# w1 first, w2 by column halves, and the stores on ScalarE's queue in a fused attention and soft-MoE kernel

## The edit

All eight stages of w1 are now loaded and multiplied before any of w2, with the hidden values of the two groups in separate PSUM banks and separate places of SBUF. The combine coefficients are turned between the w1 products of the second group. w2 is laid out in two halves of 256 columns; four stages (two of each group) hold one half. After the first half's stages its slot outputs are spread, and after one further stage the first 256 columns of all 24 tiles are combined, copied and stored; the second half follows after the last stage. A PSUM bank holds two tiles of 256 columns. The stores are issued by ScalarE: three of 1 MB for the first half and six of 512 KB for the second. The output tensor has the layout (half, partition, tile, 256 columns), and the host puts it in order. SyncE issues loads only. New semaphores are declared accordingly.

```diff
         hr = g[:, 2, 0:FE]
-        hT = g[:, 2, FE:2 * FE].rearrange("p (a b) -> p a b", b=P)
+        hT = [g[:, 2, FE:2 * FE].rearrange("p (a b) -> p a b", b=P), gT[:, 8:16, :]]
...
                  for i, row in enumerate(spots)]
-        o_all = nc.alloc_sbuf_tensor_at("o_all", [P, N, DM], f32, offset=in_hi)
+        HC = DM // 2
+        PAIRS = N // 2
+        o_place = [nc.alloc_sbuf_tensor_at("o_a", [P, 8, 2 * HC], f32, offset=in_wout),
+                   nc.alloc_sbuf_tensor_at("o_b", [P, 4, 2 * HC], f32, offset=tmp_places[2]),
+                   nc.alloc_sbuf_tensor_at("o_c", [P, 12, 2 * HC], f32, offset=in_att)]
+
+        def o_out(ch, j):
+            if ch:
+                return o_place[2][:, j, :]
+            return o_place[0][:, j, :] if j < 8 else o_place[1][:, j - 8, :]
...
-        o_bank = [hb[:, 0, :], hb[:, 1, :], at[:, 0, :], at[:, 1, :], at[:, 2, :], gb[:, :], mb[:, :], sl[:, :]]
+        o_bank = [[at[:, 0, :], at[:, 1, :], gb[:, :]], [at[:, 2, :], sl[:, :], at[:, 0, :], at[:, 1, :], gb[:, :]]]
+        h_banks = [hb[:, 0:2, :], at[:, 0:2, :]]
+        y_bank = [[at[:, 2, :], sl[:, :]], [hb[:, 0, :], hb[:, 1, :]]]
...
+        STORES = ((0, 0, 4), (0, 4, 4), (0, 8, 4)) + tuple((1, 2 * k, 2) for k in range(6))
         block = ctx.enter_context(nc.Block())
...
                 dst = place[stage % SLOTS][c][:, :]
-                src = (w1, w2)[stage % 8 // 4][4 * (stage // 8) + c, stage % 4]
+                i = stage - 8
+                src = w1[4 * (stage // 4) + c, stage % 4] if i < 0 else w2[i // 4, 4 * (i // 2 % 2) + c, i % 2]
                 if part is not None:
...
-            ov = out.rearrange("(n p) d -> p n d", p=P)
-            for o in range(N // 2):
-                sp.wait_ge(o_dve, o + 1)
-                sp.wait_ge(o_act, o + 1)
-                sp.dma_start(ov[:, 2 * o:2 * o + 2, :], o_all[:, 2 * o:2 * o + 2, :]).then_inc(stored, 16)
-            sp.wait_ge(stored, 16 * (N // 2))
-
...
-            for grp in range(2):
-                if grp:
-                    pe.wait_ge(relu_dve, 1)
-                    pe.wait_ge(relu_act, 1)
-                for kd in range(KD):
-                    stage = 8 * grp + kd
-                    pe.wait_ge(stage_ready[stage % SLOTS], 64 * (stage // SLOTS + 1))
-                    for half in range(2):
-                        for c in range(4):
-                            i = mm(hb[NS * c:NS * c + NS, half, :], siT[:, kd, :],
-                                   place[stage % SLOTS][c][:, 512 * half:512 * half + 512], start=kd == 0, stop=kd == KD - 1)
-                    i.then_inc(stage_used, 1)
-                if grp:
-                    pe.wait_ge(hT_sb, 2)
-                pe.wait_ge(relu_dve, grp + 1)
-                for ft in range(FET):
-                    if ft == FET // 2:
-                        pe.wait_ge(relu_act, grp + 1)
-                    i = transpose(at[:, ft // 4, (ft % 4) * P:(ft % 4) * P + P], hr[:, ft * P:ft * P + P])
-                    if ft % 4 == 3:
-                        i.then_inc(hT_psum, 1)
-                for ft in range(FET):
-                    if ft % 4 == 0:
-                        pe.wait_ge(hT_sb, 2 * grp + 1 + ft // 4)
-                    stage = 8 * grp + 4 + ft // 2
-                    if ft % 2 == 0:
-                        pe.wait_ge(stage_ready[stage % SLOTS], 64 * (stage // SLOTS + 1))
-                    elif stage == 15:
+            def expert_hidden(grp, kd):
+                stage = 4 * grp + kd
+                pe.wait_ge(stage_ready[stage], 64)
+                for half in range(2):
+                    for c in range(4):
+                        i = mm(h_banks[grp][NS * c:NS * c + NS, half, :], siT[:, kd, :],
+                               place[stage][c][:, 512 * half:512 * half + 512], start=kd == 0, stop=kd == KD - 1)
+                i.then_inc(stage_used, 1)
+
+            def expert_turns(grp):
+                for half in range(2):
+                    pe.wait_ge((relu_dve, relu_act)[half], grp + 1)
+                    if grp:
+                        pe.wait_ge((cT_act, cT_dve)[half], N // 8)
+                    for j in range(4):
+                        ft = 4 * half + j
+                        i = transpose((gb, mb)[half][:, j * P:j * P + P], hr[:, ft * P:ft * P + P])
+                    i.then_inc(hT_psum, 1)
+
+            def combine_turns():
+                pe.wait_ge(comb_step, 8)
+                for j in range(N // 4):
+                    if j < 2:
+                        pe.wait_ge((hT_act, hT_dve)[j], 1)
+                    else:
+                        pe.wait_ge((cT_act, cT_dve)[j % 2], j // 2)
+                    for m in range(4):
+                        x = c_hl[:, 4 * j + m, :, :].rearrange("p a b -> p (a b)")
+                        for r in (slice(0, 2 * NS), slice(2 * NS, 4 * NS)):
+                            i = mm((gb, mb)[j % 2][r, m * P:m * P + P], x, ident[:, :], start=True, stop=True)
+                    i.then_inc(cT_psum, 1)
+
+            def expert_out(stage):
+                ch, grp, fth = (stage - 8) // 4, (stage - 8) // 2 % 2, stage % 2
+                cs = slice(HC * ch, HC * ch + HC)
+                pe.wait_ge(stage_ready[stage % SLOTS], 64 * (stage // SLOTS + 1))
+                for j in range(4):
+                    ft = 4 * fth + j
+                    if ch == 0 and j == 0:
+                        pe.wait_ge((hT_act, hT_dve)[fth], grp + 1)
+                    if stage == 15 and j == 2:
                         pe.wait_ge(last_ready, 64)
                     for c in range(4):
-                        w = place[stage % SLOTS][c][:, :].rearrange("p (a n) -> p a n", n=DM)
-                        i = mm((at[:, 2, :], sl)[grp][NS * c:NS * c + NS, :], hT[:, ft, NS * c:NS * c + NS],
-                               w[:, ft % 2, :], start=ft == 0, stop=ft == FET - 1)
-                    if ft % 2:
-                        i.then_inc(stage_used, 1)
-                if grp == 0:
-                    pe.wait_ge(comb_step, 8)
-                    for j in range(N // 4):
-                        if j >= 2:
-                            pe.wait_ge(cT_dve if j % 2 else cT_act, j // 2)
-                        for m in range(4):
-                            x = c_hl[:, 4 * j + m, :, :].rearrange("p a b -> p (a b)")
-                            for r in (slice(0, 2 * NS), slice(2 * NS, 4 * NS)):
-                                i = mm((gb, mb)[j % 2][r, m * P:m * P + P], x, ident[:, :], start=True, stop=True)
-                        i.then_inc(cT_psum, 1)
-
-            pe.wait_ge(y_sb, 2)
-            pe.wait_ge(cT_dve, N // 8)
-            mm(mb[:, :], srep[:, :], so, start=True, stop=True).then_inc(rep_psum, 1)
-
-            pe.wait_ge(cT_act, N // 8)
-            pe.wait_ge(s4_act, 1)
-            pe.wait_ge(s4_dve, 2)
-            for n in range(N):
-                if n >= 8:
-                    pe.wait_ge(o_act if n % 2 else o_dve, n // 2 - 3)
-                mm(o_bank[n % 8], cT4[:, n, :], s4[:, :], start=True, stop=True).then_inc(o_psums, 1)
+                        i = mm(y_bank[ch][grp][NS * c:NS * c + NS, 0:HC], hT[grp][:, ft, NS * c:NS * c + NS],
+                               place[stage % SLOTS][c][:, HC * j:HC * j + HC], start=ft == 0, stop=ft == FET - 1)
+                i.then_inc(stage_used, 1)
+
+            def slot_rows(ch):
+                cs = slice(HC * ch, HC * ch + HC)
+                pe.wait_ge(y_sb, 2 * ch + 2)
+                pe.wait_ge(hT_dve, 2)
+                mm(mb[:, cs], srep[:, :], so[:, cs], start=True, stop=True).then_inc(rep_psum, 1)
+
+            def combine(ch):
+                cs = slice(HC * ch, HC * ch + HC)
+                pe.wait_ge(s4_act, ch + 1)
+                pe.wait_ge(s4_dve, 2 * ch + 2)
+                if ch == 0:
+                    pe.wait_ge(hT_act, 2)
+                for j in range(PAIRS):
+                    q = PAIRS * ch + (j - len(o_bank[ch]) if j >= len(o_bank[ch]) else -1)
+                    if q >= 1:
+                        pe.wait_ge((o_dve, o_act)[q % 2], q // 2 + 1)
+                        pe.wait_ge((o_act, o_dve)[q % 2], (q + 1) // 2)
+                    elif q == 0:
+                        pe.wait_ge(o_dve, 1)
+                    for m in range(2):
+                        i = mm(o_bank[ch][j % len(o_bank[ch])][:, HC * m:HC * m + HC], cT4[:, 2 * j + m, :], s4[:, cs],
+                               start=True, stop=True)
+                    i.then_inc(o_psums, 1)
+
+            for kd in range(KD):
+                expert_hidden(0, kd)
+            expert_hidden(1, 0)
+            expert_turns(0)
+            expert_hidden(1, 1)
+            combine_turns()
+            expert_hidden(1, 2)
+            expert_hidden(1, 3)
+            expert_turns(1)
+            for stage in range(8, 13):
+                expert_out(stage)
+            slot_rows(0)
+            expert_out(13)
+            combine(0)
```

(88 more changed lines are left out.)

## The computation

```python
def _attn_ref(q, k, v, mem_k, mem_v):          # chunks of 32 rows, context 16 left, 8 right, 8 memory keys
    ...
        a = np.exp(scores)
        a = a / (np.sum(a, axis=-1, keepdims=True) + 1e-09)
        out[:, :, c_start:c_end] = np.matmul(a, v_full)

def _moe_ref(x, w_in, w_out, a, b):            # x 3072x512, w_in 512x2048, w_out 2048x512
    h = x @ w_in
    h2 = h * h
    h3 = h2 * h
    P = a[0] + a[1] * h + a[2] * h2 + a[3] * h3
    Q = 1.0 + np.abs(b[0]) * np.abs(h) + np.abs(b[1]) * h2
    g = P / (Q + 1e-06)
    return (g @ w_out).astype(np.float32)

def _moe2_ref(x, phi, w1, w2):                 # 8 experts, 4 slots each, w1 512x1024, w2 1024x512 per expert
    logits = x @ phi
    d = logits - logits.max(0, keepdims=True)
    d = np.exp(d)
    d /= d.sum(0, keepdims=True) + 1e-09
    slot_input = (d.T @ x).reshape(E, S_per_e, D)
    for e in range(E):
        h = np.maximum(slot_input[e] @ w1[e], 0.0)
        slot_out[e] = h @ w2[e]
    slot_out = slot_out.reshape(n_slots, D)
    c = logits - logits.max(1, keepdims=True)
    c = np.exp(c)
    c /= c.sum(1, keepdims=True) + 1e-09
    return (c @ slot_out).astype(np.float32)
```

## Where the time went without the edit

| what | value |
| --- | --- |
| time, median of 3 runs | 564.64 us (564.57 to 565.42) |
| profiled execution, its own time | 565.67 us |
| profiled execution, its span | 563.8 us |
| PE (TensorE) busy | 519.8 us, 92% of the span |
| DVE (VectorE) busy | 443.6 us, 79% |
| ACT (ScalarE) busy | 409.9 us, 73% |
| read from HBM / written | 77.99 MB / 6.29 MB |
| weight stage loads | 60 of 512 KB, median 8.2 us from issue to landing, and 8 halves |
| output stores | 12 of 512 KB, median 5.3 us from issue to landing |
| mean granted TensorE clock | 0.973 of full speed |

### Profiler output for the unedited kernel

One profiled execution on the slowest core, in us unless ns is written; L12 is line 12 of the kernel. 1 busy time (PEld: TensorE's weight loads), 2 busy tenths in 40 slices (PEclk: granted clock), 3 DMA queues, 4 the chain that ended last, 5 costly groups with the idle time before them and its releaser, 6 DMA issues.

```text
span 563.8 us, 15480 instructions
## 1 busy us (share of the span) xinstructions
PE 519.8 (92%) x6406; PEld 375.5 (67%) x6406; DVE 443.6 (79%) x821; ACT 409.9 (73%) x776; POOL 0.2 (0%) x4
## 2 busy tenths in 40 slices
PE   2889999999999999999999999999999997789770
PEld 1657877877787778777877787778777875235230
DVE  2898888999899889998998899989988996502051
ACT  2776888888888888888888888888888887111131
POOL 0000000000000000000000000000000000000000
PEclk9999999999999999999999999999999998699976
DMA  8950683113202220222113211221120479989939
GB/s 349 424 214 2 232 331 96 34 63 96 95 25 73 96 95 24 74 96 95 26 72 96 95 26 72 96 95 36 62 96 2 152 248 409 359 309 412 404 114 355
DMA packets 25365, 85.28 MB, mean 151 GB/s; under 512 B 2640, under 2 KB 2768, under 8 KB 23760
## 3 DMA queue, kind: packets, MB, share of 16 engines
q1 hardware_dynamic: 25152, 84.09, 40.5%
q10 hardware_dynamic: 144, 0.20, 0.1%
HBM read 77.99 MB, written 6.29 MB: 149 GB/s over the span
## 4 chain that ended last, share of the span: by engine, by line
PE 83%; DVE 6%; SPq 3%; DMA 3%; issue 2%; ACT 1%; DVEq 0%; ACTq 0%
PE hb L389 17%; PE hb L391 15%; PE hb L390 15%; PE gb L328 9%; PE sl L437 4%; PE mb L413 4%; PE at L328 4%; SPq L246 3%; PE at L366 3%; PE at L342 3%; DMA place<-w 2%; PE mb L428 1%; PE hb L570 1%; PE sl L552 1%; PE mb L421 1%
## 5 line engine op out<-in xcount | busy, mean ns | idle before, releaser
L389 PE MATMUL hb<-w_hi,x_hi 128*128 128x512 f32 x384 | 163.1, 425 | 1.8 <-DVE x_lo L838 1.8
L391 PE MATMUL hb<-w_hi,x_lo 128*128 128x512 f32 x384 | 152.4, 397 | 0.0
L390 PE MATMUL hb<-w_lo,x_hi 128*128 128x512 f32 x384 | 151.9, 396 | 0.0
L389 PEld LDWEIGHTS hb<-w_hi,x_hi 128*128 128x128 f32 x384 | 72.9, 190 | 33.5 <-issue 18.4
L391 PEld LDWEIGHTS hb<-w_hi,x_lo 128*128 128x128 f32 x384 | 72.5, 189 | 17.0
L847 DVE SCALAR_TENSOR_TENSOR qq<-h,bm,ab 128x512 f32<-128x512 f32 x96 | 71.8, 748 | 12.7 <-ACT h L653 12.7
L390 PEld LDWEIGHTS hb<-w_lo,x_hi 128*128 128x128 f32 x384 | 73.1, 190 | 12.1
L651 ACT ACTIVATE hs<-hb 128x512 f32<-128x512 f32 x96 | 56.6, 589 | 30.1 <-PE hb L391 30.0
L658 ACT ACTIVATE qq<-qq,cq 128x512 f32<-128x512 f32 x96 | 69.8, 728 | 10.4 <-DVE qq L847 10.3
L852 DVE SCALAR_TENSOR_TENSOR tt<-tt,cst,hs 128x512 f32<-128x512 f32 x96 | 72.2, 752 | 3.4
L862 DVE SCALAR_TENSOR_TENSOR g<-tt,cst,qq 128x512 f32<-128x512 f32 x96 | 71.5, 746 | 2.0
(11 more groups left out here) (136 smaller groups left out, 546.8 us busy)
## 6 DMA issues: line engine op xcount, KB each, us to landing
place<-w SPq DMA_DIRECT2D x60, 512.0 KB, 8.2
v_in<-v_windows SPq DMA_DIRECT2D x24, 520.0 KB, 5.2
kw<-k_windows SPq DMA_DIRECT2D x24, 512.0 KB, 4.8
qT<-q_t SPq DMA_DIRECT2D x24, 256.0 KB, 3.1
out_dram<-o_all SPq DMA_DIRECT2D x12, 512.0 KB, 5.3
wout<-w_out_t SPq DMA_DIRECT2D x4, 1024.0 KB, 20.6
wout<-w_out SPq DMA_DIRECT2D x4, 1024.0 KB, 10.0
g<-w_in SPq DMA_DIRECT2D x3, 1024.0 KB, 9.2
```

The source lines that it names most:

```text
L389: mm(o, x_hi[:, p, xs], w_hi[:, f, kd, :], start=kd == 0, stop=False)
L390: mm(o, x_hi[:, p, xs], w_lo[:, f, kd, :], start=False, stop=False)
L391: i = mm(o, x_lo[:, p, xs], w_hi[:, f, kd, :], start=False, stop=kd == KD - 1)
```

## Forecast, written ahead of the run

Bound first by transfers, then by a dependent chain: 538.0 (last weights) + 4.5 (delay) + 5.4 (chain) + 10.3 (second-half stores) = 558.2 us span, plus 0.8 offset: 559.0 us, with 8 chances in 10 for 556.0 to 563.0 us.

## Measured

New time over old: 0.9888, so faster.

The changed kernel takes 558.5 us (median of 4 runs, 556.71 to 560.42) where the kernel before takes 564.61 us (median of 4, 563.76 to 565.42). The ratio is 0.9888, with a 95% interval of 0.986 to 0.9916. The profiled execution took 559.89 us and has a span of 558.0 us; before these were 565.67 and 563.8 us, so the time lies 1.9 us above the span in both.

What follows compares the result with a forecast made beforehand.

Steps and rivals of the forecast that it cites:

- the idle stretch behind the weights: From 540 to 545 us the DMA engines move nothing; 3.5 us of early stores were to fit into this gap.
- the even sharing of the DMA engines: While the last weights load, loads and early stores were expected to share the engines evenly, delaying the last weights by 4.5 us.
- The delay of the last weights: Last w2 products, at 538.04 us before, were to start 4.5 us later because early stores share the engines with weights.
- The time of the first half: w2's first column half finished near 527 us, combined between 531 and 536 us, first store near 533.5 us.
- strongest way to slower: 256-column products cost 2.6 us a stage and store issues block ScalarE's copies, delaying the last w2 products: near 567 us.
- The chain behind the weights: Steps from last weights to next store: 1.88 us product and 0.69 us vector steps halve, 7.36 us becomes about 5.4.
- The stores of the second half: Stores after the chain, to the span's end: 18.4 less 8, about 10.3 us.
- The offset from span to time: Timed runs were taken to lie 0.8 us above the span, added to 558.2 us.
- with no delay of the weights: Case in which early stores do not push back the last weights: near 556 us.

## Review

### Why the prediction was right, and which of its terms were off

The prediction was 559.0 us, with 556.0 to 563.0 us as its range; the changed kernel takes 558.5 us, and 559.65 us when run again. The way and the size are right. Of its mechanism, the idle stretch behind the weights that is filled and the shorter chain hold; the even sharing of the DMA engines does not, and its 4.5 us came out by luck.

**The main cause.** Half of the output is out before the second half is ready, so 9.5 us of stores follow the chain in place of 18.4. The end of the last w2 products, 4.8 us later, takes back more than half of these 8.9 us. The kernel's end is set by three stretches one after the other: the last w2 products, which wait for weights; the chain from them to the first store behind them; and the stores that are then still to go. The table has them for six traces of five kernels, each counted from the first w1 product (between 495.1 and 497.9 us), and comes from their timelines by subtraction; the times are medians.

| kernel | to the end of the w2 products | to the next store | to the end | sum | time, us |
| --- | --- | --- | --- | --- | --- |
| before | 42.8 | 6.3 | 18.4 | 67.5 | 564.79 |
| changed | 47.6 | 4.7 | 9.5 | 61.8 | 558.5 |
| changed, run again beside the three below | 47.2 | 4.7 | 9.5 | 61.4 | 559.65 |
| first-half stores held until the second half is ready | 43.4 | 3.1 | 16.9 | 63.4 | 561.27 |
| first-half stores held until the last weights landed | 42.6 | 3.7 | 12.2 | 58.5 | 555.93 |
| all stores on SyncE's queue | 42.7 | 3.7 | 10.4 | 56.8 | 554.79 |

The change takes 8.9 us from the last stretch, because half of the output is already out, and 1.6 us from the chain, and it pays 4.8 us in the first stretch, where the stores in ScalarE's queue run beside the weight loads. The net is 5.7 us in the profiled executions (67.5 less 61.8) and 5.1 to 6.1 us in the medians. With no early store at all 3.5 us remain: in the profiled executions the chain is 3.2 us shorter and the stores take 1.5 us less, against 0.6 us of later products. So the stores made early are worth only 1.6 us as they were made, which is not clear of the noise, and 6.5 us (561.27 to 554.79) when they stand behind the weights in one queue. In the last two rows the engines never run empty between the weights and the end, so there the bytes set the end and not the chain.

**Point by point.**

- *The delay of the last weights.* The prediction took 4.5 us of weights to be in flight when the first store is issued near 533.5 us, had loads and stores share the engines evenly from then on, and so pushed the weights back by 4.5 us. The last w2 products start at 542.56 us in place of 538.04, 4.5 us later. That the stores do this is shown twice: held until the weights have landed, or issued from SyncE's queue, they leave the last 64 products without a wait. But it is not done by even sharing. Issued at 532.71 us, the stores move nothing until 535.8 us; from 536 to 542 us they move 2.37 MB, while the last 0.18 MB of weights takes until 541.78 us; in the kernel before a like remainder, 0.17 MB after 536 us, was through at 537.65 us. An equal share would have put 0.18 MB of stores beside these weights, about 0.4 us at 400 GB/s (an estimate from these rows). The stores began later than assumed and then took far more than an even share; that the two together give 4.5 us is luck. A reason that fits, and that no run here tests, is the size of the packets: the packet records of the changed kernel's trace have a median of 309 ns for the stores' 8 KB and 84 ns for the last weights' 2 KB, so a weight packet that waits its turn behind a store packet takes more than four times as long. Why the stores begin 3.1 us after their issue stays open.
- *The time of the first half.* It was to be combined between 531 and 536 us, first store near 533.5 us; it was combined from 530.26 to 535.5 us, first store at 532.71 us. The prediction's strongest way to slower was that products of 256 columns cost 2.6 us a stage and that store issues block ScalarE. A stage took 1.8 us, as with 512 columns, and ScalarE's issues took 0.35 us each.
- *The chain behind the weights.* 5.4 us was forecast by halving the wide product and the vector steps (the mask of 0.75 us among them, else the sum is 5.7); 5.94 us were measured. The steps did not halve: with half the columns the product of the slot rows went from 1.88 to 1.22 us and the vector steps from 0.69 to 0.43 and from 0.75 to 0.48 us, so about 0.63 of each is left. These four steps make up the missing 0.5 us. The granted clock was 0.50 in the chain of both traces, so it does not explain the miss, but it is worth something: in the three kernels that waited 0.67 us or less for the last weights the clock stayed at 1.00, the product took 0.70 us, and where the store waits for its own copies the stretch from the end of the w2 products to the next store is 3.7 us against 4.7.
- *The stores of the second half.* 10.3 us were forecast at the old rate and 9.5 measured. The new layout writes rows of 4 and 8 KB in place of 2 KB, a term that the prediction missed altogether; 3.15 MB at 402 in place of 379 GB/s is 0.5 us of the 0.8, and the rest was not separated. With rows of 4 KB alone the kernel before went from 565.02 to 563.5 us, and its stores from 379 to 404 GB/s. The Trainium skill, in its page DMA: Bandwidth & Descriptors, section Why small descriptors are slow, gives about 3 cycles of overhead for each packet beside one cycle for 32 bytes; an estimate from that page is 2.3% between 2 and 4 KB. The traces have 6.6%, so the direction agrees and the size does not.
- *The offset from span to time.* 0.8 us was added, from a median and the span of another run; one run has 1.9 us. The span was forecast at 558.2 us and measured at 558.0: the two misses of 0.5 and 0.8 us in the terms nearly cancel, and the total is nearer than its terms. The 1.1 us missing in the offset does not show in the median either, because the profiled execution (559.89 us) was 1.4 us above the median of 558.5. That is luck too.
- *What the prediction did not see.* It named 556 us as the time "with no delay of the weights", but took the delay as given by the engines. It comes with the second queue. With all nine stores in SyncE's queue, issued at about the same moments, the delay is gone and the kernel takes 554.79 us against 559.65. The Trainium skill, in its page DMA: Bandwidth & Descriptors, section Queues, rings and completion order, says that a DMA engine takes turns between queues that have work and takes each queue's descriptors in order; the two traces agree with it, in that packets of both queues move from 536 to 542 us with two queues and the last products start at 542.56 us, while with one queue the last weights are through 1.9 us after the first store's packets begin and nothing waits. It does not account for the late start of the stores. That ScalarE's queue is slower by itself is ruled out: with the stores of the kernel before on it the time is 564.91 us against 565.02.

The 3.2 us that the chain loses in the kernel without early stores (6.3 to 3.1) divide as follows, as far as single traces tell. With all columns and the full clock nearly throughout, the kernel before took 5.05 us for this stretch when its stores had rows of 4 KB and 4.99 us when ScalarE issued them, so 1.3 us is the clock. With half the columns and the full clock it is 3.7 us, so 1.3 us is the columns. The last 0.6 us is the store that did not wait for the second half's copy. At a clock of 0.50 in both, half the columns are worth the 1.6 us of the changed kernel.

### What to carry to other kernels

In this kernel output that was ready early was worth its transfer time only where it left while the engines would have been idle. Try early stores in the same queue behind the loads that the path waits for, or hold them until those have landed: here that was worth 3.7 to 4.9 us of 559.65, nearly as much as the whole restructuring. When a forecast term comes out right, look at the transfers by queue before you believe its reason. Also ask what length of rows a new layout writes, and do not price half the columns at half the time: here it was 0.63.

### What was not expected of the hardware

- The clock behind a wait. After 4.29 us without work TensorE ran its next steps at 0.50 of full speed until about 550 us; after a wait of 0.67 us it stayed at 1.00 through the whole chain. The last wait alone does not decide it: in the kernel before, with waits for weights of 1.87, 0.52 and 1.45 us, the clock fell to 0.50 at about 540.4 us, and with rows of 4 KB and waits of 1.39, 0.52 and 1.44 us it stayed at 1.00 and the product of the slot rows took 1.12 us, not 1.88.
- Some of the spread between runs lies ahead of the tail. The four runs of the changed kernel are 556.71 and 557.11 us at a mean granted clock of 0.984 and 0.983, and 559.89 and 560.42 us at 0.978 and 0.976. In the traces the clock falls between 475 and 495 us, in every kernel, while TensorE waits for small steps of the other engines, and the length of this fall differs: the first w1 product starts anywhere between 495.13 and 497.87 us. The times of single traces were therefore compared from that product on. But the tail varies too: from that product to the first store the kernel before took 49.1 us, 48.2 us with its stores on ScalarE's queue and 47.4 us with rows of 4 KB, and neither edit touches that stretch.
- Row length above 2 KB still matters for writes to HBM: 379 GB/s with rows of 2 KB and 404 with rows of 4 KB, at the same 512 KB a store. The packet records say the same: the median packet takes 84 ns with 2 KB, about 160 ns with 4 KB and 309 ns with 8 KB.
- Stores on a second queue came late and then took nearly everything: no packet for 3.1 us after the first issue, and then, from 536 to 542 us, 2.37 MB against 0.18 MB of the weights that had been issued before them. The changed kernel run again shows the same: no packet for 2.8 us, then 2.32 against 0.24 MB from 537 to 543 us.
